# Turning the second half inside the output product of a routed tile, and spreading the weight parts

**Profiler page.** How to read it: one execution, slowest core, us unless ns; L and a number is a source line. 1 busy time by engine, 2 the same in 40 slices (tenths; PEclk the granted TensorE clock), 3 DMA queues, 4 the chain that set the end, 5 groups by cost and what they waited for, 6 DMA issues and landing times.

```text
span 938.4 us, 13766 instructions
## 1 busy us (share of the span) xinstructions
PE 854.9 (91%) x4576; PEld 724.3 (77%) x4577; DVE 341.2 (36%) x778; ACT 266.6 (28%) x563; POOL 206.0 (22%) x204
## 2 busy tenths in 40 slices
PE   5988869999999999999999999999930999999996
PEld 3555549999898998989999898999930777777775
DVE  6465642222222222222222222222260525354860
ACT  3676761101011110111111011111120535455761
POOL 4454586004022040050050050000054000011010
PEclk9999988999999999999999999999965899999999
DMA  9535565102002002002000040000008526255741
GB/s 220 100 81 115 146 221 186 52 1 89 0 0 89 0 0 89 0 3 86 0 0 0 0 150 29 0 1 1 1 17 309 175 83 213 89 177 199 255 156 43
DMA packets 80131, 79.24 MB, mean 84 GB/s; under 512 B 53278, under 2 KB 53278, under 8 KB 80096
## 3 DMA queue, kind: packets, MB, share of 16 engines
q1 hardware_dynamic: 75408, 67.74, 23.7%
q0 software_dynamic: 2240, 6.58, 1.8%
q10 hardware_dynamic: 2448, 4.49, 1.7%
HBM read 66.94 MB, written 12.65 MB: 85 GB/s over the span
## 4 chain that ended last, share of the span: by engine, by line
PE 80%; ACT 4%; DMA 4%; issue 3%; DVE 3%; POOL 2%; SPq 2%; ACTq 1%; POOLq 0%; DVEq 0%
PE ps L1169 29%; PE ps L1181 28%; PE ps L1275 8%; PE ps L1265 6%; DMA qk<-in_k_dram 2%; PE ps L1071 2%; ACT w_hi L697 2%; PE ps L1254 2%; PE ps L1055 2%; POOL sorted_x L580 1%; ACT hs L715 1%; PE ps L1095 1%; PE ps L1081 1%; PE ps L1213 1%; DMA sorted_x<-y,slot 1%
## 5 line engine op out<-in xcount | busy, mean ns | idle before, releaser
L667 ACT ACTIVATE ht_hi<-ps 128x384 fp32r<-128x384 f32 x128 | 63.0, 492 | 456.0 <-PE ps L1169 456.0
L1169 PE MATMUL ps<-xt_hi,w_hi 128*128 (+1 forms) x512 | 173.1, 338 | 4.2 <-DVEq L923 4.2
L1169 PE MATMUL ps<-xt_hi,w_lo 128*128 (+1 forms) x512 | 172.8, 338 | 0.0
L1169 PE MATMUL ps<-xt_lo,w_hi 128*128 (+1 forms) x512 | 172.8, 337 | 0.0
L1181 PE MATMUL ps<-w_hi,ht_hi 128*128 128x512 f32 x384 | 150.9, 393 | 0.0
L1181 PE MATMUL ps<-w_lo,ht_hi 128*128 128x512 f32 x384 | 150.4, 392 | 0.0
L1181 PE MATMUL ps<-w_hi,ht_lo 128*128 128x512 f32 x384 | 149.4, 389 | 0.0
L939 DVE SCALAR_TENSOR_TENSOR ht_lo<-ps,ht_hi 128x384 fp32r<-128x384 f32 x128 | 71.4, 558 | 201.6 <-ACT ht_hi L667 201.6
L946 DVE SCALAR_TENSOR_TENSOR y<-ps,pn,y 128x512 f32 x96 | 72.1, 751 | 196.3 <-PE ps L1181 196.3
L1169 PEld LDWEIGHTS ps<-xt_hi,w_hi 128*128 128x128 f32 x512 | 97.2, 190 | 5.7 <-issue 4.5
L1169 PEld LDWEIGHTS ps<-xt_lo,w_hi 128*128 128x128 f32 x512 | 97.1, 190 | 1.1
(11 more groups left out here) (147 smaller groups left out, 1049.0 us busy)
## 6 DMA issues: line engine op xcount, KB each, us to landing
raw<-in_moe_w_dram SPq DMA_DIRECT2D x48, 1024.0 KB, 6.2
sorted_x<-fill SPq DMA_DIRECT2D x20, 258.0 KB, 4.0
xs<-sorted_x ACTq DMA_DIRECT2D x17, 258.0 KB, 2.6
qk<-in_k_dram SPq DMA_DIRECT2D x16, 192.0 KB, 3.4
qk<-in_q_dram SPq DMA_DIRECT2D x16, 192.0 KB, 3.8
v_own<-in_v_dram SPq DMA_DIRECT2D x16, 192.0 KB, 2.9
v_near<-in_v_dram SPq DMA_DIRECT2D x16, 120.0 KB, 2.7
v_near<-in_v_dram SPq DMA_DIRECT2D x16, 40.0 KB, 2.8
```

The source lines that it names most:

```text
L667: a_.activation(ht_hi[:, f, :], ps[:, f % 2, 0:CH], ACT.Relu).then_inc(h_hi, 1)
L1169: last = t_.matmul(ps[:, f % 2, 0:CH], w[hf][:, d, fc], x[:, xc], start=(d == 0 and z == 0), stop=(d == DT - 1 and z == 2))
```

**Starting point.**

| | before |
|---|---|
| median of 3 runs | 936.85 us (934.53 to 938.12) |
| profiled execution, own time | 940.05 us |
| its span | 938.4 us |
| mean granted TensorE clock | 0.969 of full speed |
| TensorE busy | 854.9 us, 91% |
| VectorE / ACT / GpSimd busy | 341.2 / 266.6 / 206.0 us |

**Computes.**

```python
def _moe2_ref(x, w_gate, w_output_gate, w1, w2):      # x 1536 x 512, w1 8 x 512 x 1024, w2 8 x 1024 x 512
    logits = x @ w_gate
    e_idx = np.argmax(logits, axis=1)
    ...
    for e in range(E):
        mask = e_idx == e
        h = np.maximum(x[mask] @ w1[e], 0.0)
        ye = h @ w2[e]
        out[mask] = gate_w[mask, None] * eom[mask, e, None] * ye
```

**Patch.** On TensorE the turn of the second hidden half moves from ahead of the output product to behind 2 of its 8 steps, and the turn of the next rows behind 4 of them (three matmuls are one step). ACT takes part 3 between its two halves and parts 4 and 5 ahead of the next rows, which it copies after the second half and no longer before it. VectorE takes parts 2 and 3 ahead of the second low half and part 4 ahead of the next rows, which move behind the second low half.

```diff
 # ACT, tile(s, parts)
             hidden_hi_r(s, 0)
+            for part in parts[3:4]:
+                part()
             hidden_relu(s, 1)
+            hidden_hi_r(s, 1)
+            for part in parts[4:6]:
+                part()
             turn_tile(s + 1)
-            hidden_hi_r(s, 1)
             load_rows(s + 2)
-            for part in parts[3:]:
+            for part in parts[6:]:
                 part()
 # VectorE, tile(s, parts)
             hidden_lo(s, 0)
-            for part in parts[2:3]:
-                part()
-            turn_tile(s + 1)
             dve.wait_ge(meta_kept, s + 1)
...
             keep_meta(s + 1)
+            for part in parts[2:4]:
+                part()
             hidden_lo(s, 1)
+            for part in parts[4:5]:
+                part()
+            turn_tile(s + 1)
             dve.wait_ge(rows_free, s + 1)
...
-            for part in parts[3:]:
+            for part in parts[5:]:
                 part()
 # TensorE, tile(s, _)
-                turn_tile(s + 1)
-                turn_hidden(s, 1)
                 wait_apart(pe, wr_lo, PARTS * (e + 1))
                 for f in range(2 * FT):
+                    if f == 2:
+                        turn_hidden(s, 1)
+                    if f == FT:
+                        turn_tile(s + 1)
                     if f % FT == 0:
                         pe.wait_ge(hr_lo, s * 2 + f // FT + 1)
```

**Outcome.** New time over old: 0.9975, so close to no change.

| | before | after |
|---|---|---|
| median, 22 runs each | 936.51 us (934.33 to 940.11) | 934.37 us (932.24 to 935.48) |
| ratio, 95% interval | | 0.9975 (0.9967 to 0.9983) |
| span of the profiled execution | 938.4 us | 931.6 us |
| scaled output to scaled output, a tile without parts behind one without | 12.97 us | 12.79 us |
| first to last scaled output (14 periods) | 187.46 us | 185.85 us |

The change makes the kernel faster by 0.25%, some 2.1 us. The two spans differ by 6.8 us, which is more than the change: the first transposes of the routed stage already start 3.8 us earlier in the profile after (721.46 against 725.29 us), though nothing ahead of them was changed. So the tiles are read by their own periods, from one scaled output to the next.

The account below looks back on a forecast made before the run. The prediction took TensorE to bound the routed tiles, with ACT setting the pace where tiles with parts follow each other. Its terms, -2.8 - 0.5 + 1.2 = -2.1 us, gave 934.7 us, range 931.0 to 938.8.

Parts of the forecast that it names:

- The place and the sign: TensorE's seam between hidden and output product, costing 1.35 us a tile, gets cheaper; faster by over 0.5% had chance 0.1.
- The gain of a plain tile: At TensorE's seam in the 8 tiles without weight parts: 0.35 us less in each, 2.8 us together.
- The forecast's 1.00 us for the time after: Both turns inside TensorE's output product cost 0.41 + 0.09 us each, together 1.00 us, against 1.35 at the seam before.
- Tiles with parts: In 7 tiles the output product waits for the low half, losing 0.28 us of gain; 7 x 0.07 = 0.5 us stays.
- The growth of ACT's chain by 0.6 us in each of two successions: Where tiles with parts follow each other, ACT's 14.03 us cycle grows by 0.6 us, twice: 1.2 us lost.
- The forecast's other count there: In ACT's chain, where tiles with parts follow each other, the second relu's transposes come 1.4 us later.
- The sum: Over the routed tiles: -2.8 - 0.5 + 1.2 = -2.1 us, so 934.7 us.
- The way to the other side: VectorE's two parts make the second low half 0.8 us late in all seven tiles: 5.6 us lost, 940.4 us.

**Why the prediction was right, and which of its terms were not.**

**The outcome.** The forecast was 0.35 us less in each of the 8 plain tiles (tiles without weight parts), 0.07 less in each of the 7 with parts, and 0.6 more in each of two successions of tiles with parts: 2.1 us less in all. The timed medians differ by 2.1 us. The main cause is that TensorE no longer waits for the second relu at the seam, between the hidden and the output product, and part of that is given back at the same place, where it now waits for the low half of the first hidden half. With the turn of the second half put back there and nothing ahead of it to fill the wait, a plain tile took 13.39 us against 12.79 with the change. The kernel before had the next rows' turn in between and paid for a shorter wait: 12.97 us. The change takes 0.18 us from each of the 8 plain tiles (0.14 to 0.19 in the three that follow another plain one), 1.4 us in all; the two traces, from the first routed matmul to the last scaled output and without 0.63 us of clock in the first tile, give 2.3 us, which leaves 0.9 us for the 7 tiles with parts.

**The place and the sign** were right: TensorE bounds the plain tiles, the gain is at the seam, and it is small since the seam cost only 1.35 us in a tile of 13. That term was measured right.

**The gain of a plain tile was mis-sized**: forecast 0.35 us, measured 0.18. The forecast's 1.00 us for the time after counted two blocks of four transposes at 0.50 and nothing for the entry of the output product. The blocks cost 0.44 each, 0.12 less together, but the entry costs 0.28: the low half of the first hidden half ends at 783.79 in the tile read, the product is due at 783.66. 1.35 - 0.88 - 0.28 = 0.19. The forecast named this wait, but for tiles with parts alone; the rows' turn had covered it in all tiles. That it is a wait and no fixed cost was shown by filling both it and the next one: with the rows' turn at the seam and the hidden rows' turn behind one step (three matmuls) of the output product instead of two, the plain tile fell to 12.45 us and the kernel to 0.9919 of before. With the rows' turn at the seam alone the loss had moved to the second low half and left the tile at 12.74 to 12.79 us.

**Tiles with parts**: forecast 0.07 us less each, measured 0.10 where a plain tile follows (the pair went from 26.77 to 26.48 us, of which 0.19 are the plain tile's). This term held, with two small errors in it: the blocks cost 0.12 less, and the loss at the entry was 0.38 instead of 0.28 (770.55 to 771.40 in one such tile is 0.85, less two pitches).

**The growth of ACT's chain by 0.6 us in each of two successions was wrong.** There one tile with parts follows another and ACT sets the pace. The period went from 14.03 to 13.93 and 13.95 us, so the 1.2 us set against the gain did not come. The forecast took the 0.86 us around the row load for a piece of ACT's work and moved it along. Before, it was a wait for VectorE's copy of the rows' token numbers and an issue of 0.34 us (0.86 to 0.89 us a tile, 5.2 us in the last six tiles with parts, none after); behind two parts the copy is there and the load is issued while ACT computes. The forecast's other count there held: the copy of the second turned half begins 1.4 us later behind the scaled output (9.19 us instead of 7.81), and ACT now waits 1.55 us for it. ACT's idle times taken together hardly changed, 3.00 us before and 3.15 after; no run changed one of them alone, so how much each gave or took is a reading of the traces. With the change this chain also runs through TensorE: the output product's first six matmuls and the turn of the second half lie in it. The experiments fit that: with the rows' turn at the seam, three matmuls fewer ahead of the turn brought the periods from 13.84 and 13.81 to 13.53 and 13.52 us.

**The sum was right in part by luck.** It had 1.4 us too much gain in the plain tiles and some 0.4 too little in those with parts, against 1.2 us of loss that did not come, and these nearly cancel. The 0.3 us between the forecast of 934.7 and the measured 934.37 are the time before, 936.85 us from three runs against 936.51 from 22.

**The way to the other side**, VectorE's two parts ahead of the second low half, did not happen. In a succession after, the two parts end at 894.54, that half is written from 894.79 to 895.48 behind ACT's copy, which VectorE waits for, and its step starts at 895.71.

**What the spread of the parts is for** the forecast did not ask. With TensorE's order changed and the parts left at the end of the tile the kernel took 1.0049 of before: the three successive tiles with parts and the one behind them took 62.79 us against 54.84, since the next expert's first product waited for the low half of part 3, 6.4 us in three waits. Alone, with TensorE's order as before, the spread brought nothing (0.9999). A lone tile with parts did not need it: with the plain tile behind it, it took 26.48 us with the spread or without.

**The first tile** is a matter of the clock. TensorE comes out of an idle time of 29 us, then four transposes and a wait of 1.4 us, and its granted clock is at 1.2 GHz at first: 0.50 of full from 727.79 to 731.80 us before and from 723.96 to 726.70 after. The windows view (stretch, its length, then busy us of PE, PEld, DVE, ACT and POOL, PEclk, DMA share, GB/s) from the first routed matmul to the next tile's first, before and then after:

```profile
727.79:743.01 15.22, 14.97 (x61) 11.95 (x61) 8.66 (x13) 9.74 (x13) 0.00 (x0) 0.84 0.39 108
```

```profile
723.96:738.36 14.40, 14.38 (x61) 11.39 (x62) 8.96 (x13) 9.94 (x13) 0.00 (x0) 0.88 0.42 148
```

The mean clock is 0.84 of full before and 0.88 after; up to the first turn of hidden rows, where the two kernels do the same, the tile after is 0.63 us shorter. The Trainium skill, page "TensorE: Matmul & The Clock Gate", section "Part 1: The HAM clock gate", says that the number of matmuls at the lower clock varies from run to run for the same kernel. The traces fit that, though each kernel was profiled once: up to the first turn of hidden rows all seven kernels give TensorE the same work, and between 5 and 12 of its matmuls are drawn 0.63 us long (9 before, 6 after, 12 with the hidden rows' turn at the seam, 5 with the parts spread alone). So that share of the difference is not put down to the change.

**What to carry to other kernels.**

- When a block of filler work is moved away from a seam, list every operand that the next product needs there, not only the one whose wait is to go: the filler may have covered two waits. A turn and its copies need as much work behind them on TensorE as ACT and VectorE take together: here 6 matmuls alone were too few, 9 were enough.
- A wait shorter than the overlap of pipelined matmuls is not idle time on the matmul row. Read the weight loads' waits, or the start-to-start times against the usual pitch.
- Before moving a wait along an engine's chain as if it were work, look at what ended it; an idle stretch may vanish at its new place. Here a wait of the same engine elsewhere grew in exchange.

**What the runs showed of the hardware.**

Four transposes of 128 x 128 in fp32, whose weights were loaded ahead, delayed the matmuls behind them by 0.44 us, 0.36 us for the block and 0.08 for the first matmul behind it, though each is drawn 0.27 us long. The Trainium skill, page "TensorE: Matmul & The Clock Gate", section "Part 4: PE-mode transpose", gives about 275 ns for one 128 x 128 transpose in bf16 inside a kernel; the trace has 272 ns as the duration, but in a row one costs a third of that.

With the parts left at the end of the tile, a wait of 2.20 us of TensorE at the border of two experts was followed, 1.0 us after it, by 3.4 us at the lower clock, in which 8 matmuls came 0.42 us apart instead of 0.23: 1.5 us more. Behind the next such wait, of 1.89 us, the granted clock was 1.00 (893 to 896 us); behind the third, of 2.30 us, it was 0.50 from the first matmul on (908.20 to 911.20 us). In the first of these waits VectorE's part 3 (1.17 us, the first of the seven that begin at 873.22) had ended 2.0 us before TensorE's first matmul; that TensorE's sequencer spent them in reading the next tile's bounds and branching is a reading of the program and was not tested.
